# MLP stage of a token mixer: row statistics ahead of the low parts, two theta buffers, a later split

## The diff under test

VectorE's statistics, aggregation and seed for tile n+2 move to the head of the step, ahead of the six low parts. The split of a token operand moves from inside the loop to behind it, past the last low part. Theta gets a second buffer: ScalarE's wait on VectorE's use of it goes back by one more tile, and the readers choose the buffer by the tile's parity.

```diff
-        theta = alloc(C, "theta", [P, BD])
+        theta = [alloc(C, f"theta{k}", [P, BD]) for k in range(2)]
...
-                    dve.scalar_tensor_tensor(angle[:], turns[:], -C1, theta[:], ALU.mult, ALU.add).then_inc(theta_used, 1)
+                    dve.scalar_tensor_tensor(angle[:], turns[:], -C1, theta[n % 2][:], ALU.mult,
+                                             ALU.add).then_inc(theta_used, 1)
...
             def step_c(n, s):
                 if live(n - 1):
                     add_x2(n - 1, s - 1, 1).then_inc(x2_ready, 1)
+                if live(n + 2):
+                    spread(n + 2, s + 2, 0)
+                    spread(n + 2, s + 2, 2)
+                    variance(n + 2)
+                    seed()
                 for k in range(HB):
                     if live(n):
                         hidden_low(n, k)
-                    if live(n + 2) and k in (0, 2):
-                        spread(n + 2, s + 2, k)
                     if live(n - 1) and k in (1, 2):
                         low_y(n, k - 1)
-                    if k == 5 and z_next(n):
-                        t, number = z_next(n)
-                        low_z(t, 0, t, number)
-                    if live(n + 2) and k == 3:
-                        variance(n + 2)
-                    if live(n + 2) and k == 4:
-                        seed()
+                if z_next(n):
+                    t, number = z_next(n)
+                    low_z(t, 0, t, number)
                 if live(n + 1):
                     low_u(n + 1)
...
-            def round_turns():
-                pool.tensor_scalar(turns[:], theta[:], 1.0 / TWO_PI, ROUND, ALU.mult, ALU.add)
+            def round_turns(n):
+                pool.tensor_scalar(turns[:], theta[n % 2][:], 1.0 / TWO_PI, ROUND, ALU.mult, ALU.add)
...
             def keep_theta(n):
                 act.drain()
-                wait(act, theta_used, n - 1)
+                wait(act, theta_used, n - 2)
                 act.wait_ge(tp_ready, n)
-                act.activation(theta[:].rearrange("p (i x) -> p i x", i=2), banks[:, 6:8, 0:2 * D],
+                act.activation(theta[(n - 1) % 2][:].rearrange("p (i x) -> p i x", i=2), banks[:, 6:8, 0:2 * D],
                                ACT.Copy).then_inc(theta_ready, 1)
```

More of the change, by code:

```diff
@@ L1309, in step_c @@
                 if live(n - 2) and not (isinstance(n, int) and n == NT + 1):
-                    round_turns()
+                    round_turns(n)
                 if live(n + 2):
@@ L1352, in _ @@
             pool.wait_ge(theta_ready, NT)
-            round_turns()
+            round_turns(NT + 1)
             sums(0, 0, 1)
```

## The computation

```python
# stage 1: x = causal 7-tap convolution with softmax weights per head
# stage 2 (Fourier mixing, then an MLP)
X = np.fft.fft(np.fft.fft(x, axis=1), axis=2)
u = x + np.real(X)
un = (u - mean(u)) / np.sqrt(var(u) + 1e-06)        # over the 192 channels
x = u + np.maximum(un @ w_ch1, 0.0) @ w_ch2         # 192 -> 768 -> 192
# stage 3 (token mixing)
theta = x @ w_theta
zr, zi = x * np.cos(theta), x * np.sin(theta)
y = einsum('ts,bsd->btd', w_tok_r, zr) + einsum('ts,bsd->btd', w_tok_i, zi)   # 4224 x 4224
u = x + y
out = u + np.maximum(u @ w_ch, 0.0)
```

## The kernel as it stood

| what | value |
|---|---|
| time, median of 3 runs | 3084.9 us (3081.28 to 3085.46) |
| profiled execution, its span | 3081.0 us |
| TensorE busy (matmul / weight load) | 98% / 93% of the span |
| VectorE, ScalarE, GpSimd busy | 81%, 44%, 53% |
| chain that ended last, by engine | TensorE 72%, VectorE 12%, GpSimd's queue 6% |
| mean granted TensorE clock | 0.995 of full speed |
| MLP stage | about 388 to 973 us of the span |

### One profiled run, no edit

How to read it: one execution, slowest core, us unless ns; L and a number is a source line. 1 busy time by engine, 2 the same in 40 slices (tenths; PEclk the granted TensorE clock), 3 DMA queues, 4 the chain that set the end, 5 groups by cost and what they waited for, 6 DMA issues and landing times.

```text
span 3081.0 us, 56282 instructions
## 1 busy us (share of the span) xinstructions
PE 3016.2 (98%) x17402; PEld 2851.7 (93%) x17402; DVE 2485.8 (81%) x4461; ACT 1350.3 (44%) x2669; POOL 1625.9 (53%) x1534
## 2 busy tenths in 40 slices
PE   6898999999999999999999999999999999999999
PEld 4666589988988999999999999999999999999999
DVE  8998778888878887878788787878878787887777
ACT  2233466676675333433343343333334343334444
POOL 7997146776775554545354454545545454553221
PEclk9999999999999999999999999999999999999999
DMA  7886923333333666656666666666656665565442
GB/s 273 284 292 203 323 95 127 103 128 114 114 129 134 230 241 225 228 203 237 222 225 230 216 228 216 235 219 222 234 215 225 219 240 216 216 234 174 138 153 68
DMA packets 213165, 618.40 MB, mean 201 GB/s; under 512 B 19963, under 2 KB 61227, under 8 KB 210923
## 3 DMA queue, kind: packets, MB, share of 16 engines
q1 hardware_dynamic: 202714, 593.84, 54.8%
q10 hardware_dynamic: 10298, 22.72, 2.1%
HBM read 399.75 MB, written 216.66 MB: 200 GB/s over the span
## 4 chain that ended last, share of the span: by engine, by line
PE 72%; DVE 12%; POOLq 6%; issue 3%; ACT 3%; DVEq 2%; POOL 1%; ACTq 1%; DMA 0%; SPq 0%
PE banks L1903 64%; POOLq L1251 6%; PE banks L1714 3%; DVE hl L945 3%; DVE angle L967 2%; ACT un L1528 2%; PE banks L1817 1%; DVE angle L964 1%; PE banks L1819 1%; POOL head L1249 1%; DVEq L966 1%; DVE stats L991 1%; DVE ur L950 1%; ACT zsc L1503 1%; DVE yr L950 1%
## 5 line engine op out<-in xcount | busy, mean ns | idle before, releaser
L1903 PE MATMUL banks<-zh,wh 128*128 128x384 f32 x3828 | 1286.7, 336 | 8.6 <-DVE rbuf L1047 4.7
L1903 PE MATMUL banks<-zh,wl 128*128 128x384 f32 x3828 | 1280.2, 334 | 0.0
L1903 PE MATMUL banks<-zl,wh 128*128 128x384 f32 x3828 | 1279.5, 334 | 0.0
L1047 DVE TENSOR_TENSOR rbuf<-rbuf,banks 128x384 f32<-128x384 f32 x1161 | 642.4, 553 | 298.5 <-PE banks L1903 262.1
L1903 PEld LDWEIGHTS banks<-zh,wh 128*128 128x128 f32 x3828 | 719.5, 188 | 10.6 <-DVE wl L979 5.6
L1903 PEld LDWEIGHTS banks<-zl,wh 128*128 128x128 f32 x3828 | 719.5, 188 | 0.0
L1903 PEld LDWEIGHTS banks<-zh,wl 128*128 128x128 f32 x3828 | 719.0, 188 | 0.0
L1288 POOL TENSOR_TENSOR wsum<-wraw 128x384 f32<-128x384 f32 x176 | 178.8, 1016 | 1014.3 <-DVE wl L979 888.3
L1514 ACT ACTIVATE wh<-wsum 128x384 fp32r<-128x384 f32 x704 | 370.9, 527 | 693.1 <-PE banks L1903 687.1
L1514 ACT ACTIVATE wh<-wraw 128x384 fp32r<-128x384 f32 x528 | 278.5, 528 | 500.0 <-PE banks L1903 500.0
L979 DVE TENSOR_TENSOR wl<-wsum,wh 128x384 fp32r<-128x384 f32 x664 | 450.6, 679 | 29.9 <-ACT wh L1514 2.8
(11 more groups left out here) (160 smaller groups left out, 4474.0 us busy)
## 6 DMA issues: line engine op xcount, KB each, us to landing
wraw<-w_pairs SPq DMA_DIRECT2D x176, 768.0 KB, 6.7
rbuf<-y_scr SPq DMA_DIRECT2D x175, 768.0 KB, 5.7
y_scr<-rbuf SPq DMA_DIRECT2D x159, 768.0 KB, 4.0
xin<-x_pad SPq DMA_DIRECT2D x22, 1728.0 KB, 7.8
z_scr<-zsc SPq DMA_DIRECT2D x33, 768.0 KB, 4.0
zraw<-z_scr SPq DMA_DIRECT2D x33, 768.0 KB, 7.4
x_scr<-x1s SPq DMA_DIRECT2D x22, 576.0 KB, 3.1
mbuf<-m_scr SPq DMA_DIRECT2D x33, 384.0 KB, 3.3
```

The source lines that it names most:

```text
L1047: dve.tensor_tensor(part, part, dst(k, i), ALU.add).then_inc(r_done, 1)
L1903: last = pe.matmul(dst, l[w][:, q, :], r[par][:, operand, q, :], start=starts and q == 0 and t == 0, stop=q == 2 and t == 2, skip_group_ch ...
```

## Timing with the edit

Slower: a run takes 0.58% more time than it did.

The changed kernel took 3101.97 us in the median (3099.73 to 3103.95, 4 runs) against 3083.92 us (3081.28 to 3085.46): a ratio of 1.0058, 95% interval 1.0046 to 1.0070, so 18 us slower. Its profiled execution has a span of 3099.9 us, 18.9 us more than the one of before.

A forecast was written before the change was run, and what follows sets the result against it. TensorE was taken to bound the MLP stage, so only its waits could be won: 5.4 us for theta and 5.4 us for the last hl, 10.8 together, about 10 likely. 3084.9 - 10 gives about 3075 us, range 3069 to 3083.

The forecast's parts named there:

- the price of the head of the step: VectorE's MLP step: statistics, aggregation and seed take about 2.2 us, so the first hl comes roughly 0.4 us late.
- TensorE's waits as the limit: MLP stage: TensorE is busy almost throughout; only its weight loads' waits before the down products, 10.8 us, can be won.
- the 17.4 of the prediction: MLP stage: a step of about 17.4 us that repeats once for each of 33 tiles.
- Theta's second buffer: MLP stage, before the down products: TensorE's wait for theta, 5.4 us of weight loads, goes with two buffers.
- The statistics ahead of the low parts: Head of VectorE's step: they fall largely into 1.80 us idle for hh; the last hl comes about 1 us earlier.
- The way to a slower kernel that the prediction named: Head of each MLP step: 1.5 us more wait, hl some 0.6 us late, about 3095 us; chance of slower 0.07.

## Review

### Why the prediction was wrong

The prediction was 3075 us, a gain of about 10; measured were 3101.97 us, 18 us slower than before. The main cause: moved to the head of the step, two small operations of VectorE, `ve` and the seed made from it, run into GpSimd's two products of the tile with theta's sine and cosine (`zsc`, 1.85 us each) and are held until these end, in seven of 28 steps also by the rounding of theta behind them. The seed's median went from 0.17 to 1.64 us. With GpSimd's products made to wait for the seed, and nothing else changed, every seed took 0.17 us and the kernel 3072.47 us instead of 3101.97. With the aggregation, `ve` and the seed put back among the low parts it took 3071.64 us. Both are faster than before (ratios 0.9963 and 0.9961).

VectorE had been idle for 74 of 400 us in the kernel before, yet that idle time doesn't absorb the hold, because the hold closes a loop. ScalarE's sines (L1503) start when VectorE's angle is done:

```profile
639.51 0.84 ACT L1503 ACTIVATE zsc<-angle 128x768 f32<-128x768 f32 x1 [4.05 <-DVE angle L971]
...
658.04 0.85 ACT L1503 ACTIVATE zsc<-angle 128x768 f32<-128x768 f32 x1 [4.41 <-DVE angle L971]
```

Followed in the changed kernel's timeline from 639.51 us: ScalarE's sines to GpSimd's first product, 2.73 us; the two products, 3.65 us, to 645.89; the held seed's end 0.03 us later; VectorE's low parts and the angle reduction, nearly without a gap, 12.09 us, to 658.01; and the next sines start at 658.04. Together 18.53 us, the length of this step. The 12.09 us hold a second delay, the angle's first operation with 1.85 us against 0.96. In five early steps it took 0.96 to 1.00 us, and `ve` and the seed alone were held; these steps took 18.15 to 18.19 us, so the hold at the head is enough. Between 508 and 676 us the angle reductions of the changed kernel follow one another every 18.15 to 19.18 us. With the products behind the seed the loop is open, and two of them lie 17.33 us apart, the step that TensorE's own work takes (it is then busy for 400.00 of 400 us):

```profile
627.70 0.56 DVE L971 TENSOR_SCALAR angle<-angle 128x768 f32<-128x768 f32 x1
...
645.03 0.56 DVE L971 TENSOR_SCALAR angle<-angle 128x768 f32<-128x768 f32 x1
```

The step of the prediction that failed is the price of the head of the step, the four statistics, the aggregation and the seed ahead of the first `hl`: "with the fourth about 2.2 us. So the first hl comes roughly 0.4 us late". The durations behind it were read where GpSimd stood idle, waiting 13.63 us for that very seed (the first line below is the instruction that ended the wait). In a step of the steady state the same chain took 3.92 us in the changed kernel, as GpSimd's products lie there, and 2.26 us with the products behind the seed: the 2.2 us were right for a VectorE that nothing holds. The trace of before showed the products' place: they ran from 652.42 to about 656.07, and the seed was to end, by the prediction's own count, at about 654.95.

```profile
381.68 0.20 POOL L1314 TENSOR_TENSOR newton<-rstd 128x4 f32<-128x4 f32 x1 [13.63 <-DVE rstd L1004]
...
652.42 1.83 POOL L1307 TENSOR_TENSOR zsc<-UR,zsc 128x768 f32<-128x768 f32 x1 [0.22 <-ACT zsc L1506]
654.22 1.85 POOL L1308 TENSOR_TENSOR zsc<-UR,zsc 128x768 f32<-128x768 f32 x1
```

Up to then the seed ran when GpSimd had nothing to do but wait for it, and none of its 33 was held (172 ns at most).

Point by point:

- TensorE's waits as the limit: the prediction took the 10.8 us that the weight loads wait for theta and for the last `hl` as all that could be won. The size was near: without the hold the same change gains 12 to 13 us (3084.76 to 3072.47 or 3071.64). The reason given was not right, so the agreement in size proves little. Of the 21 steps of before that also split a token operand (9 to 15, 17 to 23 and 25 to 31), 20 took 17.9 us or a little more, as these two lines show, and not the 17.4 of the prediction; steps 16 and 24, which split none, took 17.43 and 17.65:

```profile
649.10 0.56 DVE L970 TENSOR_SCALAR angle<-angle 128x768 f32<-128x768 f32 x1
...
667.00 0.56 DVE L970 TENSOR_SCALAR angle<-angle 128x768 f32<-128x768 f32 x1
```

These steps and the run with the theta buffers alone point to a loop that set their length: VectorE's low parts, its angle reduction, ScalarE's sines and normalised rows, and the next `hh` and `hl`. TensorE's waits only showed it. No run opened that loop by itself, so this is argued. From 17.90 to 17.34 us in 20 steps is some 11 us of the 12 to 13, an estimate from these steps.

- Theta's second buffer, by which TensorE's wait for theta's copy was to go. It went, and with the theta buffers alone the kernel took 3085.34 us against 3084.76. The steps stayed at 17.90 us, and the time came back as waits on `hl` (5.4 to 10.8 us) and on ScalarE's copy for a transposition (4.4 us). The 5.4 us were slack in front of another limit. Whether the second buffer has a part in the gain without the hold, no run shows.
- The statistics ahead of the low parts, where they were to fall into VectorE's idle time. This was right: with the four statistics at the head and the aggregation, `ve` and the seed back among the low parts, the gain is there (3071.64 us).
- The split of the token operand, moved in the code to behind the low parts. It stood right behind the sixth low part before as well, so the order on VectorE there is the same, and it can't have had an effect.
- The way to a slower kernel that the prediction named (slower at all had a chance of 0.07): statistics that wait 1.5 us more for the updated tile or for ScalarE's normalised rows, about 3095 us. The 1.5 us were near what the seed lost (1.64 us in the median against 0.17), the time was 7 us too low, and the releaser was wrong: the wait for ScalarE was 0.39 us in the step shown, 10.8 us in 21 steps, and no wait for a tile stands in front of the statistics. What held the chain was no semaphore but the other engine's running instruction.

On the mechanism the Trainium skill, page "SBUF — State Buffer", section "Who interferes with whom", says that VectorE and GpSimd share one pair of ports, that `tensor_scalar` can enter a two-port mode that contends for this pair if its operands meet certain conditions, and that whoever issues first has the pair for the whole instruction while the other is blocked. The trace agrees with the blocking: the seed's end lies 0.03 us behind the product's. Whether the seed ran in such a mode the trace doesn't tell. The page also says that a VectorE instruction with at most one input in SBUF, outside the two-port modes, does not contend with GpSimd; the four statistics took 1.13 us beside a running product, as they did where the product came later. That it is this port, and not something else between the two engines, was not isolated by a run; that the meeting costs the time was.

### What to carry to other kernels

Before a VectorE instruction is moved, look at what GpSimd runs at the new place: here one of 0.17 us was held for the rest of a 1.85 us one, and the profile counted that as VectorE's busy time and not as a wait. A median far above the minimum of the same line, 1642 ns against 169, is the sign. Take durations for an estimate from a step in which the neighbouring engines are as they will be. Where a step is longer than the bottleneck engine's own work, look for the loop that sets it; removing one visible wait can then just lengthen another, as a second buffer for theta alone did (3085.34 us against 3084.76).

### What the runs showed of the hardware

The hold depends on the instruction. Beside GpSimd's work `ve` went from 0.17 us to as much as 1.85 us and the seed to 1.66 us. The operation between them, on `shift_u` and of the same shape as `ve`, starts just as the hold on `ve` ends, and took 0.15 to 0.16 us in every step. The angle's first operation, with both inputs in SBUF, went from a median of 0.96 to 1.48 us; where it started during GpSimd's update of the tile it ended 0.81 to 0.83 us behind that update. The statistics (a median of 0.35 us before, 0.34 after) and the low parts `hl`, which read PSUM (0.69 and 0.68 us), kept their times. It works the other way round as well: GpSimd's small refinement steps, 0.20 us each, take up to 0.91 us while VectorE's angle operations run, as in this stretch of the kernel with GpSimd's products behind the seed:

```profile
642.97 1.99 DVE L968 SCALAR_TENSOR_TENSOR angle<-turns,angle 128x768 f32<-128x768 f32 x2
643.07 0.91 POOL L1318 TENSOR_TENSOR newton<-newton,ve 128x4 f32<-128x4 f32 x1
```
